# Feed-forward run-up reordered, w_out split by eighths on three engines, and block copies by bank

### What is the reference?

```python
# sizes: tokens N=1536, d_model 512, E=8 experts x 4 slots, expert F=1024, d_ff=2048
x = attention(q, k, v, proj)                 # -> (1536, 512)
# soft mixture of experts
logits = x @ phi                             # (1536, 32)
d = softmax(logits, axis=0)                  # over tokens
slot_input = (d.T @ x).reshape(E, 4, 512)
slot_out[e] = np.maximum(slot_input[e] @ w1[e], 0.0) @ w2[e]
c = softmax(logits, axis=1)                  # over slots
x = c @ slot_out.reshape(32, 512)
# feed-forward
h = x @ w_in                                 # (1536, 2048)
sp = np.where(h > 20.0, h, np.log1p(np.exp(np.minimum(h, 20.0))))
g = h * np.tanh(sp)
return g @ w_out                             # (1536, 512)
```

### What does the change do?

M's last two quarters are made behind the `hidden` of units 0 and 1. w_out is cut by eighths (2 x 512 columns): GpSimd makes high parts 0 and 1, ScalarE the other six, one to a unit, and VectorE makes each low part just ahead of `activated` of the unit with the same number. In units 0 to 7 of the first block VectorE does `activated` of the unit before ahead of `cap` of its own, and from unit 3 on TensorE does `output` ahead of `hidden`. Each output bank is waited for by itself at the start of a block, VectorE copies its two banks ahead of `activated`, and the last unit of the last block finishes its banks one after another. In the experts' part a transpose and its copy are split in two, and ScalarE copies si_t ahead of an exponential. The diff leaves out the list of semaphore names.

```diff
...
@@ -329,11 +329,23 @@
             for u in range(NUN, NUN + 3):
                 step(NSB - 1, u)
         def h_psum(b):
             return units[b][:, 0:UW]
         out_psum = [banks[n] for n in (4, 5, 6, 7)]
-        m_psum = [banks[n] for n in (4, 5, 7, 6)]
+        OUT_ORDER = (0, 2, 1, 3)
+        m_psum = [out_psum[o] for o in OUT_ORDER]
+        HI_BY_POOL = 2
+        def wo_eighth(tiles, n):
+            return tiles[n // 4][:, 2 * (n % 4):2 * (n % 4) + 2, :]
+        def last_unit(t, n):
+            return isinstance(t, int) and t == NSB - 1 and n == NUN - 1
         def mm(out_, lhsT, rhs, start, stop=True):
             return nc.tensor.matmul(out_, lhsT, rhs, start=start, stop=stop, skip_group_check=True)
@@ -484,10 +496,11 @@
             for n in range(4):
                 sp.dma_start(wo_raw[n // 2][:, 4 * (n % 2):4 * (n % 2) + 4, :],
                              w_out.rearrange("(h c p) n -> p h c n", p=P, h=4)[:, n, :, :]).then_inc(wo_in[n], 16)
-            for n in range(NT):
-
-                sp.wait_ge(out_by_act if n % 4 < 2 else out_by_dve, 2 * (n // 4) + n % 2 + 1)
-                sp.dma_start(out_t[:, n // T, n % T, :], stage[:, n, :]).then_inc(stored, 16)
+            for t in range(NSB):
+                for o in OUT_ORDER:
+                    n = 4 * t + o
+                    sp.wait_ge(out_by_act if o < 2 else out_by_dve, 2 * t + o % 2 + 1)
+                    sp.dma_start(out_t[:, n // T, n % T, :], stage[:, n, :]).then_inc(stored, 16)
             sp.wait_ge(stored, 16 * NT)
@@ -560,13 +573,10 @@
                 gp.memset(hid_t[ep][:, :, :, :, :], 0.0).then_inc(hid_clear, 1)
             pool.wait_ge(hid_done, E // 2)
-            for n in range(4):
-                if n == 2:
-                    pool.wait_ge(so_done, E // 2)
-                pool.wait_ge(wo_in[n], 16)
-                f = slice(4 * (n % 2), 4 * (n % 2) + 4)
-                gp.tensor_scalar(wo_hi[n // 2][:, f, :], wo_raw[n // 2][:, f, :], 1.0, 0.0, ALU.mult, ALU.add
-                                 ).then_inc(wo_hi_cut, 1)
+            pool.wait_ge(wo_in[0], 16)
+            for n in range(HI_BY_POOL):
+                gp.tensor_scalar(wo_eighth(wo_hi, n), wo_eighth(wo_raw, n), 1.0, 0.0, ALU.mult, ALU.add
+                                 ).then_inc(wo_hi_by_pool, 1)
             def ff_step(j, u):
                 at = lagged(j, u, 2, NUN)
@@ -670,10 +680,10 @@
             sc.copy(lT[:, :], banks[4][:, 0:LW]).then_inc(l_copied, 1)
             act.wait_ge(fit_sub_done, 1)
             sc.activation(fit_row[:, :], fit_row[:, :], ACT.Exp).then_inc(fit_exp_done, 1)
+            act.wait_ge(sit_done, 1)
+            sc.copy(si_t[:, :, :].rearrange("p c s -> p (c s)"), banks[6][:, 0:C * NS]).then_inc(sit_copied, 1)
             act.wait_ge(c_max_done, 1)
             sc.activation(cn[:, :, :], cn[:, :, :], ACT.Exp).then_inc(c_exp_done, 1)
-            act.wait_ge(sit_done, 1)
-            sc.copy(si_t[:, :, :].rearrange("p c s -> p (c s)"), banks[6][:, 0:C * NS]).then_inc(sit_copied, 1)
             for ep in range(E // 2):
                 act.wait_ge(hid_done, ep + 1)
                 if ep >= 2:
@@ -715,24 +725,30 @@
                 act.wait_ge(ln_done, nth(t, NUN, n))
                 sc.activation(fr[n % 2][:, :], fr[n % 2][:, :], ACT.Exp, scale=-1.0).then_inc(r_done, 1)
+            def cut_w_out_high(n):
+                act.wait_ge(wo_in[n // 2], 16)
+                sc.copy(wo_eighth(wo_hi, n), wo_eighth(wo_raw, n)).then_inc(wo_hi_by_act, 1)
             copy_parts(0)
             copy_parts(1)
             copy_high(0)
-            copy_parts(2)
             copy_high(1)
             def ff_step(j, u):
-                if first(j) and u == 1:
-                    exponent(0, 1)
-                    copy_parts(3)
-                    copy_high(2)
-                    invert(0, 0)
-                    copy_high(3)
-                    return
-                if first(j) and u == 2:
-                    cut_high(0, 0)
-                    exponent(0, 2)
-                    invert(0, 1)
+                if first(j) and 1 <= u < NUN:
+                    if u >= 2:
+                        cut_high(0, u - 2)
+                    exponent(0, u)
+                    if u >= HI_BY_POOL:
+                        cut_w_out_high(u)
+                    if u == 1:
+                        copy_parts(2)
+                        copy_parts(3)
+                    invert(0, u - 1)
+                    if u == 1:
+                        copy_high(2)
+                        copy_high(3)
                     return
                 at = lagged(j, u, 0, NUN)
                 if at:
@@ -746,8 +762,11 @@
                 at = lagged(j, u, 3, NUN)
                 if at and at[1] == NUN - 1:
                     t, n = at
-                    act.wait_ge(out_done, nth(t, NUN, n))
                     for o in range(2):
+                        if last_unit(t, n):
+                            act.wait_ge(bank_done, 2 * o + 1)
+                        else:
+                            act.wait_ge(out_done, nth(t, NUN, n))
                         sc.copy(stage_rows(t, o), out_psum[o]).then_inc(out_by_act, 1)
             feed_forward(act, ff_step)
@@ -854,7 +873,9 @@
             dve.wait_ge(logits_done, 1)
             ve.tensor_reduce(neg_max[:, :], banks[4][:, 0:LW], AX.X, ALU.max, negate=True).then_inc(d_max_done, 1)
             dve.wait_ge(d_transposed, 1)
-            ve.tensor_copy(dn[:, :, :].rearrange("p n s -> p (n s)"), banks[6][:, 0:NT * NS]).then_inc(dn_done, 1)
+            ve.tensor_copy(dn[:, 0:4, :].rearrange("p n s -> p (n s)"), banks[5][:, 0:P]).then_inc(dn_done, 1)
+            dve.wait_ge(d_transposed, 2)
+            ve.tensor_copy(dn[:, 4:NT, :].rearrange("p n s -> p (n s)"), banks[6][:, P:LT * P]).then_inc(dn_done, 1)
             dve.wait_ge(max_turned, 1)
             link(ve.tensor_reduce(neg_top[:, :], banks[2][0:1, 0:P].rearrange("p (b s) -> p s b", b=4), AX.X, ALU.min))
@@ -906,10 +927,12 @@
             def cut_w_out(n):
-                dve.wait_ge(wo_hi_cut, n + 1)
-                f = slice(4 * (n % 2), 4 * (n % 2) + 4)
-                ve.tensor_tensor(wo_lo[n // 2][:, f, :], wo_raw[n // 2][:, f, :],
-                                 wo_hi[n // 2][:, f, :].bitcast(F32), ALU.subtract).then_inc(wo_lo_cut, 1)
+                if n < HI_BY_POOL:
+                    dve.wait_ge(wo_hi_by_pool, n + 1)
+                else:
+                    dve.wait_ge(wo_hi_by_act, n - HI_BY_POOL + 1)
+                ve.tensor_tensor(wo_eighth(wo_lo, n), wo_eighth(wo_raw, n), wo_eighth(wo_hi, n).bitcast(F32),
+                                 ALU.subtract).then_inc(wo_lo_cut, 1)
             def pack_m(n):
@@ -943,38 +966,37 @@
                 ve.tensor_tensor(g[n % 2][:, :], fv[n % 2][:, :], fr[n % 2][:, :], ALU.mult).then_inc(g_done, 1)
             def ff_step(j, u):
-                if first(j) and u == 0:
-                    pack_m(0)
-                    pack_m(1)
-                if first(j) and u in (1, 2, 3):
-
+                if first(j) and u < NUN:
+                    if u == 0:
+                        pack_m(0)
+                        pack_m(1)
+                    else:
+                        cut_w_out(u - 1)
+                        activated(0, u - 1)
+                    cap(0, u)
                     if u == 1:
                         pack_m(2)
-                    cap(0, u)
-                    activated(0, u - 1)
-                    if u == 1:
                         pack_m(3)
                     products(0, u)
-                    if u == 2:
-                        cut_w_out(1)
+                    if u == NUN - 1:
+                        cut_w_out(u)
                     return
                 at = lagged(j, u, 0, NUN)
                 if at:
                     cap(*at)
                     products(*at)
-                if first(j) and u == 0:
-                    cut_w_out(0)
+                at = lagged(j, u, 3, NUN)
+                if at and at[1] == NUN - 1:
+                    t, n = at
+                    for o in range(2, 4):
+                        if last_unit(t, n):
+                            dve.wait_ge(bank_done, 2 * (o - 2) + 2)
+                        else:
+                            dve.wait_ge(out_done, nth(t, NUN, n))
+                        ve.tensor_copy(stage_rows(t, o), out_psum[o]).then_inc(out_by_dve, 1)
                 at = lagged(j, u, 1, NUN)
                 if at:
                     activated(*at)
-                if first(j) and u in (4, 5):
-                    cut_w_out(u - 2)
-                at = lagged(j, u, 3, NUN)
-                if at and at[1] == NUN - 1:
-                    t, n = at
-                    dve.wait_ge(out_done, nth(t, NUN, n))
-                    for o in range(2, 4):
-                        ve.tensor_copy(stage_rows(t, o), out_psum[o]).then_inc(out_by_dve, 1)
```

(79 more changed lines are left out.)

### What does the profiler show before the change?

The page is one execution under the profiler, slowest core; times in us unless marked ns, Lnnn a source line. Parts: engine busy times, 40 slices in busy tenths (PEclk is TensorE's granted clock), DMA queues, the critical chain, the costliest instruction groups (busy, mean ns, idle before and its releaser), DMA issues.

```text
span 492.7 us, 7308 instructions
## 1 busy us (share of the span) xinstructions
PE 444.7 (90%) x2631; PEld 303.2 (62%) x2631; DVE 306.6 (62%) x505; ACT 302.9 (61%) x462; POOL 128.3 (26%) x87
## 2 busy tenths in 40 slices
PE   4569999999999999999998899919979799989995
PEld 3447676666666767667654332307858588868884
DVE  5255655656565555665546421399999988896841
ACT  3377778787878877777853100536538757674740
POOL 2050404013030310300000000183425635553560
PEclk9899999999999999999999999867999999989999
DMA  9798965689675988578558799930000200020002
GB/s 197 157 190 171 197 139 120 142 316 222 133 161 112 378 171 247 135 172 302 172 187 326 247 401 388 385 117 1 0 0 1 85 1 0 0 85 0 0 0 85
DMA packets 50943, 75.66 MB, mean 154 GB/s; under 512 B 24832, under 2 KB 27776, under 8 KB 50816
## 3 DMA queue, kind: packets, MB, share of 16 engines
q1 hardware_dynamic: 50408, 73.85, 52.4%
q10 hardware_dynamic: 504, 1.39, 1.2%
HBM read 51.45 MB, written 3.15 MB: 111 GB/s over the span
## 4 chain that ended last, share of the span: by engine, by line
PE 70%; DVE 15%; issue 5%; ACT 5%; SPq 2%; DMA 2%; ACTq 1%; DVEq 0%
PE unit L339 30%; PE o_acc L339 23%; PE unit L1058 12%; DVE g L943 3%; DVE fe L924 3%; DVE fu L932 2%; DVE nmax L787 2%; PE o_acc L1024 2%; ACT fr L714 1%; DVE wo_lo L911 1%; PE unit L1130 1%; ACT fr L716 1%; DMA op<-bit 1%; PE o_acc L1086 1%; DMA turned<-in_q 1%
## 5 line engine op out<-in xcount | busy, mean ns | idle before, releaser
L787 DVE TENSOR_REDUCE nmax<-unit 128x1 f32<-128x768 f32 x96 | 91.8, 956 | 87.6 <-PE unit L339 86.7
L613 ACT ACTIVATE probs<-unit,shift,keep 128x768 f32<-128x768 f32 x96 | 95.5, 995 | 53.2 <-DVE shift L790 53.2
L339 PE MATMUL unit<-op 128*128 128x512 f32 (+1 forms) x384 | 92.7, 364 | 4.0 <-DMA op<-bit 4.0
L578 POOL TENSOR_TENSOR g_lo<-g,g_hi 128x1024 fp32r<-128x1024 f32 x24 | 72.3, 3011 | 78.7 <-ACT g_hi L707 78.7
L1058 PE MATMUL unit<-ident,probs 128*128 128x128 f32 x576 | 81.7, 278 | 6.4 <-ACT probs L613 6.2
L1058 PEld LDWEIGHTS unit<-ident,probs 128*128 128x128 f32 x576 | 62.6, 140 | 40.1 <-ACT probs L613 25.3
L622 ACT COPY turned<-unit 128x768 f32<-128x768 f32 x96 | 76.5, 797 | 0.3 <-PE unit L1058 0.3
L339 PE MATMUL o_acc<-turned,vn 128*64 128x384 f32 x384 | 71.9, 498 | 0.0
L339 PEld LDWEIGHTS unit<-op 128*128 128x128 f32 x384 | 59.2, 192 | 13.7 <-issue 8.7
L526 POOL TENSOR_SCALAR cuts<-qk_t 128x768 fp32r<-128x768 f32 x14 | 11.6, 833 | 138.8 <-ACT qk_t L605 107.1
L943 DVE TENSOR_TENSOR g<-fv,fr 128x1024 f32<-128x1024 f32 x24 | 45.0, 1874 | 4.2 <-ACT fr L716 4.2
(11 more groups left out here) (139 smaller groups left out, 558.3 us busy)
## 6 DMA issues: line engine op xcount, KB each, us to landing
w<-in_moe_w SPq DMA_DIRECT2D x16, 2048.0 KB, 11.0
op<-cuts SPq DMA_DIRECT2D x31, 384.0 KB
op<-cuts SPq DMA_DIRECT2D x31, 192.0 KB
w_in_sb<-in_moe_w_in SPq DMA_DIRECT2D x4, 1024.0 KB, 14.1
wo_raw<-in_moe_w_out SPq DMA_DIRECT2D x4, 1024.0 KB, 14.5
vn<-in_v SPq DMA_DIRECT2D x8, 384.0 KB, 3.3
out_x<-stage SPq DMA_DIRECT2D x12, 256.0 KB, 2.2
qn<-in_q SPq DMA_DIRECT2D x14, 192.0 KB, 4.6
```

Of the source, the lines that this page charges most:

```text
L339: return nc.tensor.matmul(out_, lhsT, rhs, start=start, stop=stop, skip_group_check=True)
L578: gp.tensor_tensor(g_lo[n % 2][:, :], g[n % 2][:, :], g_hi[n % 2][:, :].bitcast(F32), ALU.subtract).then_inc(g_lo_done, 1)
L613: sc.activation(probs[i % 3][:, :], unit("S", i)[:, 0:S], ACT.Exp, bias=shift[:, g % 4, t:t + 1], scale=keep[:, g % 4, t:t + 1], accum_out ...
L787: ve.tensor_reduce(nm, unit("S", i)[:, 0:S], AX.X, ALU.max, negate=True).then_inc(max_done, 1)
```

### What were the times without the change?

| what | value |
|---|---|
| median of 3 runs | 496.02 us |
| the profiled execution, its own time | 494.63 us |
| its span in the trace | 492.7 us |
| TensorE busy | 444.7 us, 90% |
| VectorE busy | 306.6 us, 62% |
| ScalarE busy | 302.9 us, 61% |
| GpSimd busy | 128.3 us, 26% |
| TensorE busy in 330 to 335 us | 1.34 of 5 us |
| TensorE busy in 360 to 365 us / 365 to 370 us | 3.90 / 2.79 of 5 us |
| TensorE busy in 385 to 390 us / 390 to 395 us | 2.93 / 3.88 of 5 us |
| TensorE busy in 400 to 430 us | all of it, 136 matmuls |
| granted TensorE clock, 330 to 335 / 335 to 340 us | 0.50 / 0.66 |
| granted TensorE clock, 440 to 450 us | 0.83 |

### What was predicted before the run?

VectorE's chain was taken as the limit until the first block is full, TensorE after that. Savings of 7.5 + 1.7 + 0.8 + 0.5 = 10.5 us gave 485.5 us, range 481.5 to 490.

### What happened to the run time?

The kernel now needs 3.0% less time.

The changed kernel takes 480.63 us (median of 4 runs, 480.28 to 481.95) against 495.91 us for the kernel before in the same comparison: a ratio of 0.9702, 95% interval 0.9667 to 0.9737, so 15.3 us less.

What follows compares the result with a forecast made beforehand.

Steps and rivals of the forecast that it cites:

- the experts' part: Experts' matmuls ahead of the first block: the splits lie on TensorE's path and give about 0.5 us.
- the run-up: Through the first block: second block's outputs start near 383.5 us in place of 391.12, a term of 7.5 us.
- the block ends: Block boundary at 438.96 us and kernel end: 1.7 us from waiting for one bank, 0.8 us from the finish.
- the tail: End of the last block: one copy of 0.69 us and its store fall away, about 0.8 us.
- Direction and place: Whole kernel faster, chance 0.93; VectorE's chain limits until the first block is full, TensorE after that.
- the second boundary: At 438.96 us: waiting for one bank, not four, saves about 1.2 us, perhaps 1 us slow clock; summed as 1.7.
- about 6.5 us earlier: First block: first g at 324 to 325.5 us, not 330.6, so output matmuls start about 6.5 us earlier, near 328.
- 6.6 to 7 us for a unit: First block: a unit takes 6.6 to 7 us against 5.9 for TensorE, so small idle gaps stay.
- The other side: First block: ScalarE's copies and TensorE's new order stretch units over 8 us, gaps lower the clock, 498 us; slower: chance 0.02.

### Why was the prediction wrong?

The kernel took 480.6 us where 485.5 was forecast. The main cause of the 15.3 us: the ends of the blocks, and not the run-up, bring the larger part. By **run-up** is meant all that the change does up to the last unit of the first block (M's quarters, w_out by eighths on three engines, the new orders there). By **block ends** is meant that TensorE waits for each output bank by itself, that VectorE copies its two banks ahead of `activated` (which makes g), and that the last unit of all finishes bank by bank. The four combinations of the two halves were measured:

| | block ends of before | block ends of after |
|---|---|---|
| run-up of before | 495.9 (495.1 to 496.3 in three comparisons) | 486.3 |
| run-up of after | 490.5 | 480.6 |

The block ends give 8.8 us on the old run-up (ratio 0.9821, 0.976 to 0.9883) and 9.9 us on the new one; the run-up gives 5.8 us on the old block ends (ratio 0.988, 0.9831 to 0.9928) and 5.6 on the new. The two add up within 1 us (8.8 and 5.8 against 15.3). The intervals of the two single halves overlap (0.976 to 0.9883, 0.9831 to 0.9928), but their runs do not (485.5 to 487.0 us with the block ends alone, 489.0 to 492.7 with the run-up alone), and the profiled executions agree on the order: 9.0 and 10.5 us for the block ends, 3.4 and 4.8 for the run-up. In the traces the block ends save 5.9 us at the two boundaries and 2.0 at the tail on the old run-up, 7.9 and 2.0 on the new one.

**Direction and place: right.** Faster was forecast and came. That VectorE's chain, with ScalarE's, sets the first block and TensorE what follows is what the traces and the runs show.

**The term that failed: the block ends, put at 2.5 us, measured at 8.8 to 9.9.** The prediction's sum was 7.5 us for the run-up, 1.7 for the second boundary, 0.8 for the tail and 0.5 for the experts' part. It had 1.2 us for a shorter wait at the second boundary, perhaps 1 us of slow clock there (1.7 us for the two), and 0.8 us at the tail. Three things were too small or missing:

- The first boundary had no term of its own. TensorE waited there 3.18 us for VectorE's copy. With the new run-up and the old block ends it waits 4.41 us and then runs at the lower level of its clock (granted 0.50 in 384 to 388 us); from the `hidden` (the matmuls that make h) ahead of the boundary to the one behind it this takes 12.65 us against 7.85 with the whole change, 4.8 us. The price of a boundary was read off the kernel before, but the new run-up makes that wait longer: ScalarE and VectorE end the first block working behind TensorE. ScalarE's first copy begins 1.5 us after the end of the block's last output matmul, where in the kernel before it was 0.2 us.
- The order of VectorE's copies was not priced. With these two copies alone put back behind `activated` the kernel took 484.1 us, 3.4 us more. They had stood behind a g that TensorE did not need yet (1.85 us at 382.46 us, with the new run-up and the old block ends).
- The tail was put at one copy of 0.69 us and its store. From the last matmul to the end of the span it fell from 5.1 to 3.1 us: in the kernel before four stores of 256 KB left together after the last matmul, now the first three leave while TensorE still works.

The clock belongs to the waits. In the kernel with the new run-up and the old block ends both boundaries were followed by a low granted clock (0.50, then 0.74; 0.59 at the second), in the changed kernel by neither. In time: waiting bank by bank is worth 4.4 us at the two boundaries (all block ends of before against VectorE's copies alone put back). TensorE's waits there fell from 6.3 to 3.4 us; the other 1.5 us are the same matmuls at the lower clock. Over the whole span the mean granted clock was 0.962 to 0.981 in the runs of the kernel before and 0.975 to 0.993 in those of the changed one. The Trainium skill says in "TensorE: Matmul & The Clock Gate", What's actually happening, that the low level is the default and activity releases it; the traces agree in part, with 0.50 behind 4.41 us of idle and 1.00 behind 1.64, but also 1.00 behind the 3.18 us of the kernel before.

**The run-up: 7.5 us forecast for the second block's start, 5.6 to 5.8 measured, so about 2 us too much, and the reason was wrong.** The prediction counted output matmuls "about 6.5 us earlier" as the gain. They came 11.2 us earlier, and that is not what pays: with `hidden` put back ahead of `output` (the 24 matmuls by w_out), so that they began 7.0 us later again (5.8 counted from the layer's start), the kernel took 481.0 us, the same as the changed one (480.6). The second block's first output came 9.15 us earlier with the whole change, but only 5.5 us earlier with the new run-up and the old block ends: the rest of that, too, is the boundary. What counts is when VectorE and ScalarE finish the block: g of its last unit starts 5.8 us earlier. Of that about 1.7 us is no effect of the change. In the profiled run before, the clock had fallen (granted 0.56 and 0.50 in 311 to 314 us), and from the matmul that starts on so_part to the first `hidden` it took 7.57 us; the same code with only the block ends changed took 5.93 us, at full clock. Against that run, g of unit 7 is 4.0 us earlier. The forecast of 6.6 to 7 us for a unit was near for the middle ones (6.4 us between g's), but the first two distances are 8.2 and 7.2 us and the last is 9.6, because VectorE takes up the next unit's steps and a last low part of w_out ahead of that g.

The prediction read that g of the first unit was held by a low part of a whole quarter, then by packing M's third quarter, and then took 2.90 us beside GpSimd. That was right in part. It left out `cap` of unit 1 (326.01 us, 1.72 us), which stood there too:

```profile
325.36 0.73 DVE L918 SCALAR_TENSOR_TENSOR m_pack<-m_hi,neg_lo_m,o_acc 128x512 fp32r<-128x512 f32 x1
326.01 1.72 DVE L924 TENSOR_SCALAR fe<-fe 128x1024 f32<-128x1024 f32 x1
```

Against the kernel with only the block ends changed, the first g starts 3.7 us earlier: 2.3 us because the packing and `cap` now stand behind it, 1.0 because VectorE's low part can start sooner (GpSimd's high part is half as long), 0.5 because the low part is shorter. It came at 321.1 to 322.3 us, where 324 to 325.5 was forecast. With low parts two eighths at a time the kernel took 484.3 us (3.7 more, of which the trace shows 2.4 in this layer), and with all eight high parts on GpSimd 485.1 us (4.5 more): g then took 2.05 and 3.36 us in place of 1.2. The Trainium skill has in "GPSIMD Engine Reference", Specifications, that GpSimd shares its SBUF interfaces with VectorE and contends with instructions of two SBUF inputs; g is one, and these runs agree.

**The experts' part: 0.5 us forecast, 0.1 measured.** The first expert matmuls did begin earlier, by 0.3 us (the second turn of the hidden rows at 282.33 instead of 282.64), but so_part, the experts' last partial result, was copied at 307.84 against 307.92 us. The chain of waits of the kernel after names what took it back:

```profile
282.46 0.37 SPq L448
282.83 0.04 issue
282.87 21.15 DMA w<-in_moe_w
304.02 0.14 issue
304.15 3.66 PE unit L351 x32
```

The last experts' weights land at 304.0 us, and TensorE waits 0.56 us for them. The gain was lost to the weights' transfer. The first expert matmuls start at 275.2 to 275.4 us in all six profiles with the split transpose and at 275.6 and 275.7 in the two without it, so the 0.3 us are real; so_part came anywhere from 307.5 to 309.4 us with it, so of its 0.1 us one cannot say more than that it is small.

**The other side**, 498 us because the extra work on ScalarE stretches each unit of the first block to over 8 us: not seen. The seven distances between g of units 0 and 7 sum to 50.7 us, 7.2 each, against 49.9 before: on average the units did not get shorter, they began earlier.

**What stays open.** In 5 to 6 us of run-up the even low parts, GpSimd's relief and the order of `activated` overlap: the two that were undone alone cost 3.7 and 4.5 us, more together than the whole, so they do not add; nor do they by the traces, 2.4 and 3.4 us at g of unit 7 where the whole run-up gives 4.0. M's quarters behind the first units, `activated` ahead of `cap` and the splits in the experts' part were not tried alone. Why the run-up is worth 5.6 to 5.8 us by the run times and 3.4 and 4.8 by the profiled executions was not settled: the run times of one kernel differ by 1.5 to 6 us among themselves.

### What carries over to other kernels?

Price each boundary between blocks for itself, and price it again for the new arrival times: a wait for the last of four copies costs its own length and, when TensorE then works at the low clock, about 1.5 to 2 us more. (Here a boundary took 6.2 us beside its waits at full clock, and 7.8 to 8.2 at the low one.) When a buffer is handed back to the engine that sets the pace, put that hand-back ahead of work nobody waits for yet, and wait per buffer. An earlier start of TensorE was worth nothing here, where two other engines pace the block: what to watch is when the block's last element-wise result comes.

### What did the runs show of the hardware?

- The granted clock fell to 0.59 behind 1.85 us of idle (the second boundary with the old block ends), and in the kernel before it stayed at 1.00 behind 3.18 us of idle at its first boundary. Gaps of 2.3 us in the first block were followed or accompanied by the low clock in three profiles (granted 0.50 from 359.7, 363.3 and 364.6 us) and not in two others. The length of one gap alone does not say whether the clock falls.
- The same code ran the making of M once at a granted clock of 0.50 and once at 1.00 (311 to 314 us, the kernel before and the one with only new block ends), with TensorE busy through 311 to 316 us in both: 1.6 us of one profile that belong to no change.
- GpSimd beside VectorE: a multiply of two SBUF tiles of 1,024 columns took 1.21 us alone, 2.05 and 2.90 us beside GpSimd's one-input copies and 1.3 to 3.4 us beside its two-input subtraction. What sets the length is how much of the GpSimd instruction is left when the multiply starts. Of the 192 multiplies that make g in the eight profiles, 123 started under a GpSimd instruction, and every one of them ended 1.07 to 1.09 us behind that instruction's end; the other 69 took 1.21 to 1.23 us. That fits a multiply that waits until GpSimd is done.
